# Tile 3's x gets its own buffer and is loaded before the paddings of experts 4 to 7

### What is the reference?

```python
def sm_attn(qq, kk, vv): ...             # softmax attention
p_packed = sm_attn(p, k, v)              # 8 x 8 heads, 32 packs, 576 tokens of 64
x = sm_attn(q, p_packed, p_packed)       # as 4608 rows of 512
...
expert_idx = argmax(normed(x) @ normed(expert_emb).T / tau)
for e in range(8):
    mask = expert_idx == e
    h = maximum(x[mask] @ w1[e], 0)      # 512 x 1024
    out[mask] = gate_w[mask, None] * (h @ w2[e])
...
h = out @ w_in                           # 512 x 2048
g = h * sigmoid(h)
return g @ w_out
```

### What does the change do?

Tile 3's x is loaded into a new buffer `x_third`, placed behind the two `fm` buffers, and VectorE reads it from there. The load is issued when the padding of expert 3 has landed and the squares of the attention's rows are done. The paddings of experts 4 to 7 are issued after it, and the wait for all of them stands before the load of tile 4.

```diff
         fm = [f.put(f"fm{n}", [P, 7, HW], F32) for n in range(2)]
+        x_third = f.put("x_third", [P, DM], F32)
@@
                 src = in_blocks(x_rows_d[bass.ds(row, P), :])
+                to = x_in[par] if past(t, 4) else (x_in[0], x_third)[t - 2]
                 for b in range(4):
-                    sp.dma_start(as_blocks(x_in[par], b), src[:, b]).then_inc(x_in_done[par], 16)
+                    sp.dma_start(as_blocks(to, b), src[:, b]).then_inc(x_in_done[par], 16)
@@
             load_x(2, 0)
-            for e in range(3, E):
+            pad(3)
+            sp.wait_ge(sq_done, TPB * B)
+            sp.wait_ge(pad_out, 32)
+            load_x(3, 1)
+            for e in range(4, E):
                 pad(e)
             sp.wait_ge(pad_out, 16 * (E - 2))
-            sp.wait_ge(sq_done, TPB * B)
             sp.wait_ge(up_done, 2)
-            load_x(3, 1)
             sp.wait_ge(place_done, 1)
@@
-                dve.transpose(bank[2], x_in[par]).then_inc(xT_done, 1)
+                dve.transpose(bank[2], x_third if isinstance(t, int) and t == 3 else x_in[par]).then_inc(xT_done, 1)
```

### What does the profiler show before the change?

The page is one execution under the profiler, slowest core; times in us unless marked ns, Lnnn a source line. Parts: engine busy times, 40 slices in busy tenths (PEclk is TensorE's granted clock), DMA queues, the critical chain, the costliest instruction groups (busy, mean ns, idle before and its releaser), DMA issues. The chain is left out here.

```text
span 1412.2 us, 27707 instructions
## 1 busy us (share of the span) xinstructions
PE 1378.3 (98%) x9507; PEld 1243.6 (88%) x9508; DVE 977.2 (69%) x1410; ACT 460.6 (33%) x681; POOL 662.7 (47%) x519
## 2 busy tenths in 40 slices
PE   7999999999999999999999999999999999999998
PEld 4666678878888888887999999999999999999998
DVE  5888555545555555576887777787797778777874
ACT  4887400240001120203333334344453333333331
POOL 2466707797622770507677777776541011101111
PEclk9999999999999999999999999999999999999999
DMA  9994764886733662635545554554674343334330
GB/s 353 364 360 150 249 169 110 240 265 156 211 97 104 201 212 71 152 72 194 149 119 129 141 133 120 141 134 121 226 240 140 118 145 123 136 117 144 123 137 38
DMA packets 296475, 233.22 MB, mean 165 GB/s; under 512 B 173656, under 2 KB 256984, under 8 KB 288864
## 3 DMA queue, kind: packets, MB, share of 16 engines
q1 hardware_dynamic: 261424, 154.88, 37.9%
q10 hardware_dynamic: 26736, 58.65, 12.7%
q0 software_dynamic: 8256, 18.96, 3.6%
HBM read 145.01 MB, written 87.42 MB: 165 GB/s over the span
## 5 line engine op out<-in xcount | busy, mean ns | idle before, releaser
L862 PE MATMUL ps<-wf,xf 128*128 128x256 f32 x3024 | 365.0, 284 | 4.2 <-DVE xf L1941 4.0
L862 PEld LDWEIGHTS ps<-wf,xf 128*128 128x128 f32 x3024 | 364.5, 193 | 4.6 <-ACT cb L1398 4.2
L862 PE MATMUL ps<-xf,wf 128*128 128x256 f32 x2646 | 319.8, 284 | 0.4 <-ACT cb L1343 0.4
L862 PEld LDWEIGHTS ps<-xf,wf 128*128 128x128 f32 x2646 | 318.4, 192 | 1.0 <-ACT cb L1343 0.8
L862 PE MATMUL ps<-weights,xT 128*128 (+1 forms) x1008 | 243.2, 397 | 6.8 <-POOL weights L2083 2.6
L862 PE MATMUL ps<-weights,hT 128*128 (+1 forms) x1032 | 241.4, 390 | 1.5 <-DVE hT L1822 1.5
L862 PEld LDWEIGHTS ps<-weights,hT 128*128 128x128 f32 x1032 | 193.7, 188 | 42.0 <-issue 1.8
L862 PEld LDWEIGHTS ps<-weights,xT 128*128 128x128 f32 x1008 | 186.8, 189 | 46.7 <-issue 9.9
L2251 POOL DMA_INDIRECT out<-o_sb,tok_u x36 | 39.4, 1094 | 315.7 <-DVE o_sb L1991 265.6
L2083 POOL TENSOR_TENSOR weights<-stage,weights 128x1024 fp32r<-128x1024 f32 x56 | 132.6, 2400 | 113.3 <-ACT weights L1231 113.3
L1231 ACT CAST weights<-stage 128x1024 fp32r<-128x1024 f32 x56 | 57.9, 1052 | 373.3 <-PE ps L862 195.7
(11 more groups left out here) (233 smaller groups left out, 1712.3 us busy)
## 6 DMA issues: line engine op xcount, KB each, us to landing
g_rows<-h SPq DMA_DIRECT2D x144, 256.0 KB, 2.6
raw<-g_rows SPq DMA_DIRECT2D x36, 1024.0 KB, 4.9
stage<-w ACTq DMA_DIRECT2D x53, 512.0 KB, 4.3
w_forms<-fm ACTq DMA_DIRECT2D x16, 896.0 KB, 5.0
y_rows<-y_sb SPq DMA_DIRECT2D x43, 256.0 KB, 3.6
x_in<-x_rows SPq DMA_DIRECT2D x164, 64.0 KB
wf_f<-w_forms SPq DMA_DIRECT2D x11, 896.0 KB, 6.3
q_sb<-qT SPq DMA_DIRECT2D x8, 1152.0 KB, 9.8
```

The costliest lines, as they stand in the source:

```text
L862: mm = pe.matmul(o, left(a_), right(b_), start=first and n == 0, stop=last and n == 2)
```

### How long did it take before?

| what | value |
|---|---|
| median of 3 runs | 1413.74 us (1413.12 to 1414.6) |
| profiled execution, its own time | 1414.09 us |
| its span | 1412.2 us |
| TensorE matmul busy (PE) | 1378.3 us, 98% |
| VectorE busy (DVE) | 977.2 us, 69% |
| GpSimd busy (POOL) | 662.7 us, 47% |
| ScalarE busy (ACT) | 460.6 us, 33% |
| DMA traffic | 233.22 MB, mean 165 GB/s |

### Faster or slower?

New time over old: 1.0028, so close to no change.

The changed kernel takes 1417.52 us (median of 11 runs, 1414.89 to 1421.04) against 1413.74 us; the ratio is 1.0028, with a 95% interval of 1.0017 to 1.0039. It is slower by 0.28%. The profiled execution took 1421.04 us, with a span of 1419.2 us.

A forecast was written before the change was run, and what follows sets the result against it. TensorE was taken as the bound from about 157 to 200 us. From 1413.74 us, 0.6 came off for the gap before tile 3 and 0.3 went back for the later y store: 1413.4 us, between 1412.3 and 1415.2.

The forecast's parts named there:

- the forecast 0.6: TensorE before tile 3's first product: earlier x closes its 0.71 us idle gap, of which 0.6 us is taken off.
- the term for the store of y: Sync queue behind the four moved paddings: y's store goes out a microsecond or two later, costing TensorE 0.3 us.
- The delay: Four paddings issued near 173 to 177 us, landing near 181: tile 4's x and y's store a microsecond or two later.
- The slack: Split of h ends at 190.24 us, TensorE needs it at 191.34: 1.1 us spare, 0.5 with the gain.
- The subtraction: The store's delay about eats the slack before tile 2's second product, so 0.3 us is taken back.
- way to the other side: Paddings land late beside weight loads, y's store slips 3 to 4 us, TensorE stands 3: about 1416.8 us; slower, chance 0.05.

The follow-up runs named there:

- changed, two tiles written out: The changed kernel with TensorE's tiles 2 and 3 written out of the loop and no filler matmuls added: 1418.33 us, ratio to before 1.0038.

### Why was the prediction wrong?

Forecast was 1413.4 us, within 1412.3 to 1415.2, and 0.92 for no change. Measured were 1417.52 us against 1413.74 for the kernel before and, in a second series, 1417.86 against 1411.75; the change makes the kernel slower by 0.28% (0.17 to 0.39).

**The main cause.** The sync queue now waits for two landings of paddings in turn, with tile 3's four transfers between, before it reaches the first store of y. That store frees the only y buffer. TensorE therefore idles 4.26 us in front of tile 2's second product, and its clock falls to 0.50 for part of that product, which takes 7.36 us instead of 5.61. Together that is 6.0 us, less what the earlier x wins in this pair of profiles; from tile 0's second product to the turning of h of tile 3 the changed kernel takes 35.27 us and the one before 30.42.

**The gain is not shown.** Forecast was that the early x would take away a gap of 0.71 us, worth 0.6. From the turning of h of tile 2 to tile 3's first product TensorE took 1.74 us before (183.87 to 185.61) and 0.79 after (184.88 to 185.67): 0.95 us won. But two other kernels that load tile 3's x in its old place have no such gap: with the new buffer and the old order the same piece took 0.80 us (181.62 to 182.42), with the store of y held back 1.02. The gap stood in one of three profiles, so that the forecast 0.6 is near the 0.95 of one pair proves little. The version that loads x early and delays nothing took 1410.98 us against 1411.75, ratio 0.9995 (0.9985 to 1.0005).

**The step that failed** is the term for the store of y: it was to be a microsecond or two later, and 0.3 us of TensorE's time. The path of that store had been named correctly. Delay, slack and the subtraction were all too favourable.

- The delay. Measured from the start of turning h of tile 2, the store was issued after 1.20 us before and 5.14 us after, 3.94 us later. The prediction let x start near 169.5, the other paddings be issued by 177 and land near 181. On the clock of the kernel before (1.35 us taken off) x started at 171.2, the paddings were issued by 179.3, and tile 4's x, the first thing behind their landing, started at 184.8. That is 3.8 us behind the forecast 181, of which 1.7 came in before the x: padding 3 itself was issued at 166.7 on that clock and not at 164.8. Issuing x and the four paddings took 0.6 us more than allowed, and from the last of them to tile 4's x it took 5.5 us where 4 were allowed. In the profile of the second series padding 3 was no later than assumed, and the store still came 3.4 us later than before: x started 5.3 us behind padding 3, where the estimate was 3 to 4 for the landing, and tile 4's x 5.8 us behind the last padding. The size of such a wait was there to be read: the trace of the kernel before has 6.0 us from the last of its five paddings to the x behind them (169.96 to 175.97), 5.2 of them spent waiting.
- The slack. It was put at 1.1 us, 0.5 after the gain. But TensorE does not start the moment that the split of h ends: in the changed kernel 0.44 us passed (195.20 to 195.64), with the new buffer and the old order 0.51. With that, and with x in time, nothing is left: in that last run the store of y was as early as before and TensorE still stood 0.24 us.
- The subtraction. A delay of 1 to 2 us against a slack of 0.5 gives 0.5 to 1.5 us by the prediction's own figures, not 0.3.

The way to the other side that the prediction named, the store 3 to 4 us later and TensorE idle for 3 us, is the wait that came. The reason it gave, paddings landing several microseconds later beside the weight loads, is only a part: it is that two landings are waited for in turn.

Delay and idle time go together from run to run. "Store" is the time from the start of turning h of tile 2 to the issue of the first store of y, "idle" that of TensorE before tile 2's second product, "product" what that product took, each from one profile:

| kernel | store, us | idle, us | product, us |
|---|---|---|---|
| changed, first store of y moved forward | -3.28 | 0 | 5.61 |
| changed, padding 3 on its own semaphore | -1.12 | 0 | 5.61 |
| new buffer, old order | 1.06 | 0.24 | 5.71 |
| before | 1.20 | 0 | 5.61 |
| before, store held back by one more padding | 3.53 | 2.45 | 7.32 |
| changed, second series | 4.61 | 3.79 | 8.15 |
| changed, two tiles written out | 4.93 | 3.96 | 8.32 |
| changed | 5.14 | 4.26 | 7.36 |
| old buffer, new order | 5.80 | 4.92 | 7.80 |

In the rows with a gap of 2 us or more the idle time is the first column less 0.8 to 1.1 us: behind that, each microsecond by which the store is later is one of TensorE.

**The clock was left out.** Neither the sum nor the strongest way to the other side, which ended at 1416.8 us, had a term for it. It is 1.7 to 2.7 us of the product in each run of the table with a gap of 2 us or more. With the gap filled by 16 useless matmuls the product took 5.74 us and the kernel 1415.54, against 1417.86 for the changed one beside it. The Trainium skill, "TensorE: Matmul & The Clock Gate", "Part 1: The HAM clock gate", says that an idle array falls to 1.2 GHz; the traces agree, with a granted clock of 0.50 behind the gap of 4.26 us.

**Rivals.** With the new buffer but the old order the kernel took 1412.11 us (ratio 1.0002): the buffer is not the cause. With the new order and the old buffer it took 1416.83 (1.0036): the order is. With the two landings in turn but no early load it took 1417.31 (1.0042), and with the early load but the landings not in turn 1410.98 (0.9995): the early load is not what costs, the wait in turn is. With the old order and only the store of y held back, by one more padding and the wait for it, it took 1413.98 (1.0012, 1.0002 to 1.0022): a late store alone is enough to cost time and to bring both the gap and the lower clock, though the time rose less than the 3.26 us by which that part of the trace grew. What gave the rest back stays open.

**Moving the store forward does not settle it.** With the first store of y issued ahead of the second wait, the 4.26 us gap was gone, but the second store then went out 3.9 us behind a 2048 KB write of zeros on another queue, with weights issued behind that, and took 7.3 us to land instead of 2.1; which of the two held it was not separated. TensorE idled 1.85 us, the clock fell again, and the kernel took 1413.53 us, ratio 1.0002.

### What carries over to other kernels?

When a load is moved forward on an in-order queue and a wait for a landing has to come with it, everything behind it on that queue pays for a full landing once more; add it up down to the last thing that someone waits for, above all a store that frees a single buffer. If only one of several transfers is needed, give it a semaphore of its own and issue the others behind it before waiting: here that kept the early x and took the 4 us away (ratio to before 0.9995, where the changed kernel beside it had 1.0035). The Trainium skill, "DMA: Bandwidth & Descriptors", "Why a DMA increments its semaphore by 16 and not by 1", asks for one semaphore per transfer in flight because counts of two on one semaphore can mix; no run here shows such mixing, but it is why a shared count could not be waited on. Price a new gap of TensorE with the clock behind it, not by its length alone. And before a gap of under 1 us is taken for a prize, look for it in a second execution.

### What did the runs show of the hardware?

The granted clock fell behind short gaps: behind 1.85 us of idle time the next product took 7.37 us, and behind 2.45 us it took 7.32, against 5.61. Behind gaps of 0.94 to 1.50 us products took 5.70 to 5.75 us. A longer gap was not steadily dearer: behind 3.79 us the product took 8.15, behind 4.26 us 7.36. With the store held back alone, the windows show both levels (length, then busy time and count of TensorE's matmuls, its weight loads, VectorE, ScalarE and GpSimd, then granted clock, DMA share, GB/s):

```profile
190.00:192.00 2.00, 0.88 (x3) 0.76 (x4) 1.93 (x5) 0.00 (x0) 0.00 (x0) 0.87 0.65 181
192.00:194.00 2.00, 2.00 (x7) 1.52 (x6) 1.97 (x4) 0.00 (x0) 0.00 (x0) 0.50 0.35 136
194.00:196.00 2.00, 2.00 (x8) 1.61 (x7) 1.44 (x3) 0.00 (x0) 0.00 (x0) 0.78 1.06 372
```

A store of 256 KB landed in 2.0 us where the DMA engines were half busy (share 0.50), and in 7.3 us when it was issued 3.9 us behind a 2048 KB write on another engine's queue, with the share at 1.11. In the kernel before, the store of y issued 8.0 us behind the same write landed in 5.5 us. Six executions waited for a single padding between weight loads: from the end of its issue to the load that waited for it passed 4.2 to 5.4 us.

Executions of one kernel differ by more than this change is worth: in one series, 23 runs of the kernel before lay between 1409.82 and 1417.33 us, and the slower ones had a lower mean clock (0.998 for the fastest, 0.995 for the slowest). In the profiled execution of before, the clock is lower than 1.00 in the attention's last microseconds:

```profile
150.00:155.00 5.00, 4.53 (x15) 2.62 (x14) 2.20 (x12) 2.13 (x5) 3.77 (x4) 0.66 0.77 262
155.00:160.00 5.00, 5.00 (x29) 4.15 (x29) 3.01 (x8) 1.61 (x2) 0.41 (x1) 1.00 0.67 205
```

while the profiled execution of the changed kernel has 1.00 there. Cutting the span at events of TensorE separates that from the change.
